# Sine and cosine products that take half of their channels from SBUF instead of from TensorE

## The edit

`norm` writes the values of a local pair, for the four full tiles of tokens, into a new tile `x_loc` that keeps both local pairs side by side; the last 64 tokens of a local pair still go to `x_tok`, by an instruction of their own. `x_loc` takes no new memory: it lies on the last two chunks of `z_lo`. `back` reads it from there. In the three bodies (r > 0), for the four full tiles, `products` on TensorE transposes only the two strided chunks of channels; on VectorE each of the two multiplications becomes two of half the width, the first with `x_loc`, the second with the PSUM bank. In the prologue and for the last tile the products stay as they were.

```diff
+        with ExitStack() as zone:
+
+            sb("before_x_loc", [P, 2 * ZC_N * DM - (NT - 1) * 4 * D], F32, zone)
+            x_loc = sb("x_loc", [P, NT - 1, 2, 2 * D], F32, zone)
         sb("zone_z", [P, 2 * ZC_N * DM])
...
+        def x_places(p):
...
+            cols = tiles(p)[3]
+            if local(p):
+                return [(x_loc[:, :, p, :], 0, NT - 1), (x_tok[:, NT - 1:cols, :], NT - 1, cols)]
+            return [(x_tok[:, 0:cols, :], 0, cols)]
...
-                            to = x_tok[:, 0:cols, :].rearrange("p t (h n) -> p h t n", h=2)[:, hs, :, :]
-                            v_.tensor_tensor(to, of[:, :, :, 0:D],
-                                             rec[:, hs, 0:cols].unsqueeze(3).broadcast_to([P, len(range(2)[hs]), cols, D]),
-                                             ALU.mult).then_inc(read[place][u[0]], 1)
+                            for to, lo, hi in x_places(step[2]):
+                                ins = v_.tensor_tensor(to.rearrange("p t (h n) -> p h t n", h=2)[:, hs, :, :],
+                                                       of[:, :, lo:hi, 0:D], rec[:, hs, lo:hi].unsqueeze(3)
+                                                       .broadcast_to([P, len(range(2)[hs]), hi - lo, D]), ALU.mult)
+                            ins.then_inc(read[place][u[0]], 1)
...
-                    v_.tensor_tensor(absf[0:rows, m, :], x, absf[0:rows, m, :], ALU.mult).then_inc(s["zc"], 1)
-                    if m < NT - 1:
-                        v_.tensor_tensor(turns[:, m, :], x, turns[:, m, :], ALU.mult)\
+                    if m < NT - 1 and r > 0:
+                        loc = x_loc[:, m, :, :].rearrange("p a n -> p (a n)")
+                        half = DM // 2
+                        v_.tensor_tensor(absf[:, m, 0:half], loc, absf[:, m, 0:half], ALU.mult)
+                        v_.tensor_tensor(absf[:, m, half:DM], x[:, half:DM], absf[:, m, half:DM], ALU.mult)\
+                            .then_inc(s["zc"], 1)
+                        v_.tensor_tensor(turns[:, m, 0:half], loc, turns[:, m, 0:half], ALU.mult)
+                        v_.tensor_tensor(turns[:, m, half:DM], x[:, half:DM], turns[:, m, half:DM], ALU.mult)\
                             .then_inc(read["turned"][u[0]], 1)
...
-                    for kc in range(KC):
+                    for kc in range(0 if r == 0 or m == NT - 1 else PAIRS // 2, KC):
                         ins = nc.tensor.transpose(turned[slot][0:rows, kc * P:(kc + 1) * P],
                                                   xt[:, kc, t0:t0 + rows], ident[:, :])
```

More of the change, by code:

```diff
@@ L1088, in emit @@
                     dve.wait_ge(s["cos"], note[("cos", m)])
-                    v_.tensor_tensor(absf[0:rows, m, :], x, absf[0:rows, m, :], ALU.mult).then_inc(s["zc"], 1)
-                    if m < NT - 1:
-                        v_.tensor_tensor(turns[:, m, :], x, turns[:, m, :], ALU.mult)\
+                    if m < NT - 1 and r > 0:
[6 more added lines that the diff above has]
+                        v_.tensor_tensor(turns[:, m, half:DM], x[:, half:DM], turns[:, m, half:DM], ALU.mult)\
                             .then_inc(read["turned"][u[0]], 1)
                     else:
-                        v_.tensor_tensor(absf[TAIL:2 * TAIL, m, :], x, absf[TAIL:2 * TAIL, m, :], ALU.mult)\
-                            .then_inc(read["turned"][u[0]], 1)
+                        v_.tensor_tensor(absf[0:rows, m, :], x, absf[0:rows, m, :], ALU.mult).then_inc(s["zc"], 1)
+                        sine = turns[:, m, :] if m < NT - 1 else absf[TAIL:2 * TAIL, m, :]
+                        v_.tensor_tensor(sine, x, sine, ALU.mult).then_inc(read["turned"][u[0]], 1)
                 elif kind == "wave":
@@ L1392, in emit @@
                         slot = free("turned", n)
[L1393 to L1396, removed]
+                        for src, lo, hi in x_places(p):
+                            for t in range(max(ca, lo), min(cb, hi)):
+                                k = min(P, part * nt - t * P)
+                                ins = nc.tensor.transpose(turned[slot][:, (t - ca) * P:(t - ca) * P + k],
+                                                          src[0:k, t - lo, :], ident[0:k, 0:k])
                         ins.then_inc(full["turned"][slot], 1)
```

## The computation

```python
attn = attn / (np.sum(attn, axis=-1, keepdims=True) + 1e-09)
x = np.matmul(attn, v)                    # (B, H, S, D), then x = (B, S, H * D)
theta = x @ w_theta
cos_t, sin_t = (np.cos(theta), np.sin(theta))
zr = x * cos_t
zi = x * sin_t
y = np.einsum('ts,bsd->btd', w_tok_r, zr) + np.einsum('ts,bsd->btd', w_tok_i, zi)
u = x + y
u = u + np.maximum(u @ w_ch, 0.0)         # the input of the experts
```

## The kernel as it stood

| what | value |
|---|---|
| time, median of 3 runs | 561.27 us |
| profiled execution, its own time | 561.68 us |
| span of its profile | 559.9 us |
| TensorE matmul (PE) busy | 538.1 us (96%) |
| TensorE weight load (PEld) busy | 455.5 us (81%) |
| VectorE (DVE) busy | 320.1 us (57%) |
| ScalarE (ACT) busy | 236.9 us (42%) |
| GpSimd (POOL) busy | 109.5 us (20%) |
| mean granted clock of TensorE | 0.994 |

### One profiled run, no edit

How to read it: one execution, slowest core, us unless ns; L and a number is a source line. 1 busy time by engine, 2 the same in 40 slices (tenths; PEclk the granted TensorE clock), 3 DMA queues, 4 the chain that set the end, 5 groups by cost and what they waited for, 6 DMA issues and landing times.

```text
span 559.9 us, 13648 instructions
## 1 busy us (share of the span) xinstructions
PE 538.1 (96%) x5593; PEld 455.5 (81%) x5593; DVE 320.1 (57%) x795; ACT 236.9 (42%) x599; POOL 109.5 (20%) x123
## 2 busy tenths in 40 slices
PE   7889999999999999999999999999999999999986
PEld 5566899988866799998876799998876689998764
DVE  0346948356888823255878831454779851343783
ACT  3462745444533551343542570255433571111452
POOL 4331440000231071000221152000213134000210
PEclk9899999999999999999999999999999999999999
DMA  9871217621000116411000013531000010000002
GB/s 214 177 174 26 52 39 189 136 61 28 2 2 2 37 49 125 88 45 45 2 2 2 19 67 75 96 83 31 21 1 0 20 67 1 1 2 1 1 1 85
DMA packets 79997, 28.97 MB, mean 52 GB/s; under 512 B 75200, under 2 KB 75200, under 8 KB 79936
## 3 DMA queue, kind: packets, MB, share of 16 engines
q1 hardware_dynamic: 74592, 25.88, 19.9%
q10 hardware_dynamic: 5344, 2.23, 1.9%
HBM read 23.37 MB, written 4.72 MB: 50 GB/s over the span
## 4 chain that ended last, share of the span: by engine, by line
PE 80%; DVE 7%; SPq 5%; ACT 2%; issue 2%; DMA 1%; POOL 1%; POOLq 0%; DVEq 0%; ACTq 0%
PE acc L1227 41%; PE wide L1227 16%; PE wide L1326 4%; PE turned L1419 3%; PE turned L1360 2%; SPq L604 2%; PE turned L1461 2%; DVE nmax L982 2%; PE turned L1346 2%; PE turned L1395 2%; PE wide L1380 2%; PE wide L1305 2%; PE turned L1260 1%; DMA raw_v<-in_v 1%; SPq L607 1%
## 5 line engine op out<-in xcount | busy, mean ns | idle before, releaser
L769 POOL TENSOR_TENSOR xu_lo<-xt,xu_hi 128x576 fp32r<-128x576 f32 x15 | 21.0, 1411 | 207.3 <-ACT xu_hi L861 207.3
L759 POOL TENSOR_TENSOR probs<-probs,weight 128x128 f32<-128x128 f32 (+4 forms) x36 | 26.9, 767 | 156.9 <-DVE weight L1036 156.9
L839 ACT ACTIVATE probs<-wide,nmax 128x128 f32<-128x128 f32 (+4 forms) x72 | 39.2, 554 | 36.0 <-DVE nmax L982 35.8
L834 ACT ACTIVATE tiled<-wide,nmax 128x64 f32<-128x64 f32 x176 | 39.2, 330 | 24.0 <-DVE nmax L978 20.2
L1227 PE MATMUL wide<-w_tok_hi,z_hi 128*128 128x288 f32 x216 | 47.5, 301 | 0.0
L1227 PE MATMUL wide<-w_tok_lo,z_hi 128*128 128x288 f32 x216 | 46.3, 295 | 0.0
L1227 PE MATMUL wide<-w_tok_hi,z_lo 128*128 128x288 f32 x216 | 46.3, 295 | 0.0
L850 ACT ACTIVATE pt<-turned 128x384 f32<-128x384 f32 (+1 forms) x32 | 16.5, 516 | 56.5 <-PE turned L1360 56.5
L1227 PE MATMUL acc<-xu_hi,w_ch_hi 128*128 128x288 f32 x128 | 39.3, 307 | 1.0 <-DVE xu_lo L1125 0.9
L1227 PE MATMUL acc<-x_hi,w_qk_hi 128*128 128x288 f32 x128 | 39.7, 310 | 0.0
L982 DVE TENSOR_REDUCE nmax<-wide 128x1 f32<-128x128 f32 (+4 forms) x72 | 33.9, 512 | 8.2 <-PE wide L1331 8.1
(11 more groups left out here) (210 smaller groups left out, 1368.4 us busy)
## 6 DMA issues: line engine op xcount, KB each, us to landing
raw_q<-in_q SPq DMA_DIRECT2D x32, 128.0 KB, 2.4
out<-o_sb SPq DMA_DIRECT2D x16, 256.0 KB, 2.0
raw_k<-in_k SPq DMA_DIRECT2D x28, 128.0 KB, 2.5
raw_v<-in_v SPq DMA_DIRECT2D x14, 144.0 KB
raw_v<-in_v SPq DMA_DIRECT2D x14, 136.0 KB
raw_v<-in_v SPq DMA_DIRECT2D x32, 49.5 KB
raw_r<-in_moe_w_tok_r SPq DMA_DIRECT2D x1, 1152.0 KB, 6.3
stage<-in_moe_w_theta ACTq DMA_DIRECT2D x2, 512.0 KB, 7.4
```

The costliest lines, as they stand in the source:

```text
L759: ins = g.tensor_tensor(pr, pr, weight[:, j:j + 1].broadcast_to([P, n]), ALU.mult)
L769: g.tensor_tensor(xu[1][:, p, :], xt[:, p, :], xu[0][:, p, :].bitcast(F32), ALU.subtract)\
L834: e = a.activation(tiled[:, t, hh * W:(hh + 1) * W], wide[slot][:, at0:at0 + W], ACT.Exp, bias=nmax[:, hh, t:t + 1])
L839: e = a.activation(probs[:, hh, to0:to0 + n], wide[slot][:, at0:at0 + n], ACT.Exp, bias=nmax[:, hh, j:j + 1], accum_out=sums[:, hh, j:j + 1])
```

## Timing with the edit

The edit hardly moved the run time (-0.44%).

The changed kernel takes 558.64 us, median of 9 runs (557.05 to 560.78), against 561.27 us of the kernel before (560.38 to 562.97, 9 runs). The ratio is 0.9956, with a 95% interval of 0.9939 to 0.9974: 1.5 to 3.4 us less. The mean granted clock of TensorE is 0.994 in the profile of either kernel.

A forecast was written before the change was run, and what follows sets the result against it. The prediction took TensorE to bound the kernel where the change acts. Transposes saved (2.6 us) less the bank wait (0.5) and the prologue's norms (0.2) gave 1.9 us off: 559.3 us, range 557.9 to 561.0.

The forecast's parts named there:

- Which engine bounds: In most of the second body TensorE bounds the kernel: its two longest waits sum to 0.8 us of 105.
- what the transposes are worth: In the three bodies' products, 24 transposes fewer on TensorE, at 0.11 us each, take 2.6 us off.
- The wait for the first tile's bank: Last experts' fourth transpose waits for the bank the first tile's sine product releases: 0.15 us per body, 0.4 to 0.5 in all.
- VectorE's bill: In the bodies' products, four VectorE instructions replace two: up to 0.3 us a tile, 1.2 a body, mostly in slack.
- the bill would delay all that VectorE evicts for TensorE: In each body the full 1.2 us, plus 0.3 for norms, delays TensorE: 563.2 us; slower by over 0.2%: 0.08.
- The norms in the prologue: Eight norms of local pairs get an extra instruction each; in the prologue, where TensorE waits, that may cost 0.2 us.
- The sum: Over the whole kernel, 2.6 - 0.5 - 0.2 = 1.9 us off, giving 559.3 us.

## Afterwards

### Why the prediction was right, with two terms too small and one that no run showed

The main cause of the measured 2.6 us is that 24 transposes of 128 x 128 are gone from TensorE, which bounds the bodies. With them put back alone, and all else of the change left in, the kernel took 560.28 us against 560.55 of the kernel before in the same job, ratio 0.9995 (0.9968 to 1.0021), and each body's tail (in the chain of waits, from the first tile's product transposes to the start of the wave behind the fourth tile's) took 16.09 us again, where the changed kernel needs 15.45. With the transposes taken off and VectorE's products left as they had been, the ratio was 0.9952 (0.9930 to 0.9974) and the tail 15.31 to 15.34 us.

**Which engine bounds, and what the transposes are worth.** Said: TensorE, whose two longest waits in most of a body come to 0.8 us of 105; two of four transposes off each of 12 tiles are worth 24 x 0.11 = 2.6 us. Measured: each piece of the chain became 0.21 to 0.22 us shorter; 12 x 0.22 = 2.6. The size came from the chain's piece for four transposes, 0.44 us. From the duration of one in the records (270 ns) it would have been 6.5 us, and the interval of the measured gain ends at 3.4.

**The wait for the first tile's bank.** Said: the fourth of the last experts' transposes needs the bank that the first tile's sine product releases, 0.15 us a body, 0.4 to 0.5 in all. Right in the place, too small in the size: with the bank's products moved ahead of the others the tail fell from 15.45 to 15.19 us, so the wait costs 0.26 us a body, 0.78 in all. It has two halves. TensorE earlier by 0.2 us costs 0.12 (what was left with VectorE's products as before), and VectorE's four instructions in place of two cost 0.14. In the kernel before, the group started at 319.55 us and the bank was released at 319.67, with no wait. The two shifts together are 0.36 us (0.22 and 0.14), and 0.26 of it became wait, so only some 0.1 us was to spare; the forecast had counted with about twice that.

**VectorE's bill.** Said: up to 0.3 us a tile and 1.2 a body, mostly into slack; and if it were not slack, the bill would delay all that VectorE evicts for TensorE, to 563.2 us. The slack held: VectorE was busy for 9.1 us more in all, and outside the first tile's bank no tail showed a cost. The size did not hold. For the first two tiles of a body the bill was 0.13 to 0.14 us each, half of what was said, since the half-width products start 0.33 us apart and the full ones 0.60: 0.07 us for an extra instruction, not the 0.15 that durations (twice 0.41 against 0.67) suggest. For the third tile it was 1.7 us (2.97 us from the start of its first product to the end of its last, against 1.28 before) and for the fourth 0.9, in both of which GpSimd was at work at the same time, as the last section shows. That is 2.9 us a body, and it still cost nothing beyond the first tile's wait.

**The norms in the prologue.** Said: 0.2 us. With the new norms alone the ratio was 0.9994 (0.9973 to 1.0014), and five executions of the same prologue began their first products anywhere from 187.72 to 189.61 us. A cost of 0.2 us is neither shown nor refuted.

**The sum.** Said: 2.6 - 0.5 - 0.2 = 1.9 us off, 559.3 us. What the traces show on the path is 2.7 - 0.8 = 1.9: 16.09 to 15.45 us, three times. (The 2.7 is 3 x 0.90, the tail without the wait.) The median fell by 2.63 us, with 1.5 to 3.4 as the interval. The 1.9 lies in that interval, and the 0.7 us beyond it isn't in the tails. In the pair of profiles, 0.38 us lay ahead of the first changed instruction of TensorE, where executions of one prologue differ by 1.9 us, and 0.29 in the stretches between and behind the tails, which came to 319.57 to 320.22 us in the profiles of the six kernels. So the record does not show where that 0.7 us comes from, or that it is more than noise. That the sum met the 1.9 us of the tails is partly luck: the wait was 0.3 us larger than said, and the 0.2 us put down for the norms, which lie outside the tails, and 0.1 us more from the transposes made up for it.

### What to carry to other kernels

On an engine that bounds the kernel, price an instruction by the distance between starts, or by its piece in the chain of waits, and not by its duration: four transposes of 270 ns each were 0.44 us of the path, and two fewer took 0.22 off it.

When work moves off the bounding engine, look for the buffer whose release was only just in time. The engine that is now earlier meets it, and the release moves later if its reader got more instructions. The order of the reader's instructions then decides: those that read the scarce buffer go first (here 0.26 us of each body, at no cost that the trace shows).

The medians showed the gain of 0.4% (0.3 to 0.6), but parts of it, of 0.1% each, were less than their intervals. The same stretch of the chain, measured in each body, repeated within 0.03 us in every kernel and told the parts apart.

### What the hardware showed that I had not expected

A product of two SBUF operands took three times as long when GpSimd was at work. This is the third tile of the second body in the changed kernel, VectorE's timeline and GpSimd's:

```profile
325.79 1.20 DVE L1106 TENSOR_TENSOR absf<-x_loc,absf 128x256 f32<-128x256 f32 x1 [1.39 <-PE turned L1484]
326.91 0.41 DVE L1107 TENSOR_TENSOR absf<-turned,absf 128x256 f32<-128x256 f32 x1
327.24 1.19 DVE L1109 TENSOR_TENSOR turns<-x_loc,turns 128x256 f32<-128x256 f32 x1
328.35 0.41 DVE L1110 TENSOR_TENSOR turns<-turned,turns 128x256 f32<-128x256 f32 x1
...
325.40 1.30 POOL L789 TENSOR_TENSOR z_lo<-absf,z_hi 128x512 fp32r<-128x512 f32 x1 [9.12 <-ACT z_hi L911]
326.66 1.49 POOL L789 TENSOR_TENSOR z_lo<-turns,z_hi 128x512 fp32r<-128x512 f32 x1
```

The second of GpSimd's instructions as it was in the kernel before:

```profile
327.88 1.31 POOL L776 TENSOR_TENSOR z_lo<-turns,z_hi 128x512 fp32r<-128x512 f32 x1
```

The products that read `x_loc` begin while GpSimd's instruction runs, take 1.20 and 1.19 us, and end shortly after it (326.99 against 326.70, 328.43 against 328.15); the same form took 0.41 to 0.42 us for the first two tiles, when GpSimd was idle. Those that read one operand from PSUM take 0.41 us in either case. GpSimd pays too: the second of its instructions took 1.49 us, where the same took 1.31 in the kernel before. The Trainium skill, in "SBUF — State Buffer", section "Who interferes with whom", says that a VectorE instruction with two SBUF inputs and a GpSimd instruction that reads SBUF exclude each other for the whole instruction, while one with a single SBUF input does not; the rows agree, with 1.20 against 0.41 us. No run changed this alone, so that the cause is read from which instructions are long and from the page.

This is most of VectorE's 9.1 extra microseconds, as the groups of the two products that read `x_loc` show for the three bodies (busy us, mean ns, idle before):

```profile
L1109 DVE TENSOR_TENSOR turns<-x_loc,turns 128x256 f32<-128x256 f32 x12 | 9.5, 795 | 0.0
...
L1106 DVE TENSOR_TENSOR absf<-x_loc,absf 128x256 f32<-128x256 f32 x12 | 7.4, 614 | 14.3 <-PE turned L1484 14.2 <-issue 0.2
```

That is 16.9 us, where 24 at 0.41 would be 9.8. In each body three of the eight are long (1.17 to 1.20 us): both of the third tile and the second of the fourth. The first of the fourth tile starts only 0.16 us before the end of GpSimd's instruction and takes 0.43 us. The extra time lies in slack here, since the third tile's wave, the first that reads these products, starts only at 337.38 us, after the waves of the first two. On a kernel that VectorE bounds, an operand moved from PSUM to SBUF could cost more than the transposes save: here it made VectorE busy for 9.1 us more, and TensorE's path shorter by 2.7 at the most.
